# A filter and two feed-forward layers in one kernel: a VectorE split placed behind the right gated product, first products in other slots, longer fetch lead

### Which function is being tuned?

```python
def _attn_ref(x, filt_r, filt_i):            # x: 4 x 3008 x 256
    X = np.fft.rfft(x, axis=1)
    Y = X * (filt_r + 1j * filt_i)[None, :, :]
    return np.fft.irfft(Y, n=x.shape[1], axis=1).astype(np.float32)

def _moe_ref(x, w_in, w_out):                # 12032 tokens, 256 -> 2048 -> 256
    r = np.maximum(x @ w_in, 0.0)
    return ((r * r) @ w_out).astype(np.float32)

def _moe2_ref(x, w_gate, w_val, w_out):      # 12032 tokens, 256 -> 1536 -> 256
    g = x @ w_gate
    silu = g * (1.0 / (1.0 + np.exp(-g)))
    return (silu * (x @ w_val) @ w_out).astype(np.float32)
```

### What was edited?

In steps without a fourth slot (the odd ones from 12 on, and steps 3 to 11) the low half that belongs to slot 2 is no longer made ahead of `right_val`, but after `right_val` and the right gated product of that step, ahead of the left gated product. In steps 3 to 11 the two output products stand in slots 1 and 2 in place of 0 and 1. A b_in fetch is issued five steps ahead, early in its step's list, where the buffer's last reader stands at least six steps before its next, in place of only the first three fetches; the others stay at two steps.

```diff
+        def early_fetch(g):
+            turn = S4_TURN[g]
+            at = sorted(S4_STEPS)
+            return turn < B_IN or at[turn - B_IN] <= at[turn] - 6
...
-            return [g for m, g in S4_STEPS.items() if m == n + (5 if S4_TURN[g] < B_IN else 2)]
+            return [g for m, g in S4_STEPS.items() if m == n + (5 if early_fetch(g) else 2)]
...
         def slots_of(s):
-            return [] if s < 3 else [0, 1] if s < NF2 else [0, 1, 2, 3] if s % 2 == 0 else [0, 1, 2]
+            return [] if s < 3 else [1, 2] if s < NF2 else [0, 1, 2, 3] if s % 2 == 0 else [0, 1, 2]
...
 SyncE, step n of the first layer:
                 for g in fetch_at(n):
-                    if S4_TURN[g] < B_IN:
+                    if early_fetch(g):
                         load_b(g)
...
                 for g in fetch_at(n):
-                    if S4_TURN[g] >= B_IN:
+                    if not early_fetch(g):
                         load_b(g)
...
 VectorE, step s of the second layer:
-                    for n in ahead(s - 1, 3, LEAD - 1):
+                    for n in ahead(s - 1, 3 if (s - 1, 3) in SLOTS or s == 3 else 2, LEAD - 1):
                         low_d(n)
                     quad_gated(s - 1, 0)
...
-                for j in (1, 2):
+                for j in (1, 2) if (s, 3) in SLOTS else (1,):
                     for n in ahead(s, j, LEAD - 1):
                         low_d(n)
...
                 right_val(s)
                 quad_gated(s, 1)
-            for n in ahead(QUADS - 1, 3, LEAD - 1):
+            for n in ahead(QUADS - 1, 2, LEAD - 1):
                 low_d(n)
             quad_gated(QUADS - 1, 0)
```

### What did one profiled run look like?

The page is one execution under the profiler, slowest core; times in us unless marked ns, Lnnn a source line. Parts: engine busy times, 40 slices in busy tenths (PEclk is TensorE's granted clock), DMA queues, the critical chain, the costliest instruction groups (busy, mean ns, idle before and its releaser), DMA issues.

```text
span 2279.1 us, 32166 instructions
## 1 busy us (share of the span) xinstructions
PE 2232.0 (98%) x10245; PEld 1822.5 (80%) x10245; DVE 1681.2 (74%) x2446; ACT 1438.8 (63%) x2610; POOL 848.7 (37%) x773
## 2 busy tenths in 40 slices
PE   9999999999999999999999999999999999999997
PEld 6788888888888888888787778777777787787786
DVE  6667776655687778777665787887877878878877
ACT  5666776654566666666555566666666666665665
POOL 3112222211011221110113665756656657557535
PEclk9999999999999999999999999999999999999999
DMA  9756676655112212210115434444444444444442
GB/s 285 221 159 188 184 216 210 217 161 161 36 54 88 100 67 81 94 52 18 38 63 208 158 136 153 161 135 151 144 153 149 143 143 160 144 153 143 146 150 77
DMA packets 128697, 313.44 MB, mean 138 GB/s; under 512 B 15036, under 2 KB 52124, under 8 KB 128528
## 3 DMA queue, kind: packets, MB, share of 16 engines
q1 hardware_dynamic: 114624, 275.84, 36.5%
q0 software_dynamic: 13904, 35.55, 4.9%
HBM read 240.81 MB, written 70.52 MB: 137 GB/s over the span
## 4 chain that ended last, share of the span: by engine, by line
PE 73%; DVE 14%; issue 7%; ACT 5%; DMA 1%; DVEq 0%; POOL 0%; ACTq 0%; SPq 0%; POOLq 0%
PE psum L1923 24%; PE psum L1925 23%; PE psum L1924 23%; DVE g_lo L1531 6%; DVE g_full L1679 3%; PE psum L2053 2%; ACT g_hi L1171 1%; DVE d_full L1736 1%; DVE psum L1728 1%; ACT prod L1286 1%; DMA B_here_scratch<-b_out 1%; DVE psum L1666 1%; DVE g_more L1759 1%; PE psum L1945 1%; ACT e_full L1171 1%
## 5 line engine op out<-in xcount | busy, mean ns | idle before, releaser
L1923 PE MATMUL psum<-zq_hi,up_w 128*128 128x512 f32 (+1 forms) x1008 | 395.1, 392 | 19.1 <-DVE d_full L1736 14.9
L1925 PE MATMUL psum<-zq_hi,up_w 128*128 128x512 f32 (+1 forms) x1008 | 388.4, 385 | 0.0
L1924 PE MATMUL psum<-zq_lo,up_w 128*128 128x512 f32 (+1 forms) x1008 | 388.3, 385 | 0.0
L1531 DVE TENSOR_TENSOR g_lo<-g_more,g_hi 128x512 fp32r<-128x512 f32 (+1 forms) x357 | 323.3, 921 | 0.2
L1923 PE MATMUL psum<-g_hi,m_hi 128*128 128x512 f32 (+1 forms) x768 | 302.4, 394 | 2.0 <-DVE z_raw L1712 0.7
L1925 PE MATMUL psum<-g_hi,m_lo 128*128 128x512 f32 (+1 forms) x768 | 296.6, 386 | 0.0
L1924 PE MATMUL psum<-g_lo,m_hi 128*128 128x512 f32 (+1 forms) x768 | 296.1, 385 | 0.0
L1171 ACT ACTIVATE g_hi<-g_full 128x512 fp32r<-128x512 f32 x224 | 141.7, 633 | 193.6 <-DVE g_full L1679 165.0
L1080 POOL TENSOR_TENSOR g_more<-g_more,g_more 128x512 f32<-128x512 f32 (+1 forms) x158 | 221.2, 1400 | 86.2 <-DVE g_lo L1531 73.7
L1923 PEld LDWEIGHTS psum<-zq_hi,up_w 128*128 128x128 f32 x1008 | 189.1, 188 | 79.8 <-DVE d_full L1736 31.2
L1696 DVE SCALAR_TENSOR_TENSOR prod<-psum,act_out 128x512 f32<-128x512 f32 (+1 forms) x160 | 106.1, 663 | 185.8 <-ACT act_out L1302 185.6
(11 more groups left out here) (166 smaller groups left out, 5017.4 us busy)
## 6 DMA issues: line engine op xcount, KB each, us to landing
up_w<-u_scratch SPq DMA_DIRECT2D x144, 896.0 KB, 4.6
filt_in<-filt SPq DMA_DIRECT2D x36, 512.0 KB, 4.8
zq_raw<-z_scratch SPq DMA_DIRECT2D x44, 256.0 KB, 5.1
out<-o SPq DMA_DIRECT2D x44, 256.0 KB, 5.8
x_in<-x SPq DMA_DIRECT2D x48, 192.0 KB, 4.6
A_scratch<-a_out SPq DMA_DIRECT2D x48, 192.0 KB, 2.3
a_in<-A_scratch SPq DMA_DIRECT2D x36, 256.0 KB, 3.0
B_scratch<-b_out SPq DMA_DIRECT2D x36, 256.0 KB, 2.1
```

The costliest lines, as they stand in the source:

```text
L1531: return nc.vector.tensor_tensor(dst, full, as_f32(hi), ALU.subtract)
L1923: nc.tensor.matmul(dst, wh, vh, start=start, stop=False, skip_group_check=True)
L1924: nc.tensor.matmul(dst, wh, vl, start=False, stop=False, skip_group_check=True)
L1925: return nc.tensor.matmul(dst, wl, vh, start=False, stop=stop, skip_group_check=True)
```

### How fast was the old version?

| | |
|---|---|
| profiled execution | 2280.87 us |
| its span | 2279.1 us |
| granted TensorE clock | 0.998 |
| TensorE (PE) busy | 2232.0 us, 98% |
| VectorE (DVE) busy | 1681.2 us, 74% |
| ScalarE (ACT) busy | 1438.8 us, 63% |
| GpSimd (POOL) busy | 848.7 us, 37% |
| TensorE share of the chain that ended last | 73% |
| VectorE share of that chain | 14% |

### Did it help?

Run time went down by 0.93%.

The changed kernel takes 2261.58 us (median of 5 runs, 2259.94 to 2262.07) against 2281.75 us for the kernel before in the runs taken with it: ratio 0.9907, 95% interval 0.9892 to 0.9921. That is 20 us, or 0.9%, faster. It was forecast to be faster, by 15.5 us; the time lies just under the stated range.

A forecast was written before the change was run, and what follows sets the result against it. The prediction took TensorE to bound the second layer, stopping only for late operands, most expensively the right value. Sum: 2284.5 - 14 (split move) - 1 (first steps' slots) - 0.5 (b_in fetch), about 2269 us, range 2262 to 2281.

The forecast's parts named there:

- The mechanism: Second layer, odd steps: VectorE's low half of slot 2 delays right_val for p4; moving it starts right_val about a microsecond earlier.
- the b_in fetch: b_in fetch waits, 2.2 us in one place, possibly a fetch already with long lead: nothing to 2 us, 0.5 in the sum.
- 33 stops for the right value: Second layer, p4 of odd steps: 33 waits for d_full, 14.9 us idle, worth about 20 us, most expected back.
- the forecast's idle time plus 0.16: Each TensorE stop before p4 costs about 0.16 us more than its listed idle time: 0.68 us lost against 0.52.
- a quarter to a third of 20: Second layer: share of the gain returned through later left gated product and seed_right, and waits at p3 or even-step slots.
- The term of 14 us for the second layer: Second layer: net gain from moving the low half behind right_val, about 20 us less a quarter to a third.
- The first steps' slots: Steps 3 to 11: p3 gains one product of cover, p2 loses one; 1 us counted of 2.7 us of waits.
- The strongest way to slower: Moved half delays seed_right in 66 even steps, 0.4 us each: 26 us against 20 gained, 2291 us; chance of slower 0.06.
- The level: Whole kernel: the time before the change, 2284.5 us, from which the forecast's gains were subtracted.

### Why the kernel became faster, and where the forecast of 15.5 us fell short

**The main cause.** About 14 of the 20 us come from the split (the low half of an output product's operand) that VectorE no longer does ahead of the right value in steps with three output products. The right value is VectorE's sum that TensorE's product p4 reads; while it was late, TensorE stood still. With that move alone the kernel took 2266.0 us against 2280.5, ratio 0.994 (0.9926 to 0.9953), and TensorE's waits for the right value fell from 33 (14.9 us) to 12 (6.8 us). With the split put only one place back, between the right value and the right gated product, the same 12 waits were left and the ratio was 0.9949. So the right value's place in VectorE's order is what TensorE was waiting for.

**The mechanism was forecast rightly.** The forecast said that VectorE was busy with a low half when p7, the last up product of a step, was done, that the right value therefore came late for p4, and that the low half's own product stood far enough off to bear the move. After the change VectorE idles 0.53 us ahead of the right value in one such step (1795.46), and p4 starts without a gap.

**The step that failed: the b_in fetch.** TensorE waited once, for 2.2 us, for b_in, the rows that SyncE fetches for a job of the filter's last stage (s4). The forecast allowed nothing to 2 us for the longer lead and put 0.5 us into the sum, since the wait might be for one of the first three fetches, which had the long lead already. It was for the fourth, the first with the short lead. With the longer lead alone the kernel took 2276.2 us against 2280.5, ratio 0.9981 (0.9972 to 0.9990), about 4 us; with the long lead for the fourth fetch only, the same. With 4.3 us in place of 0.5 the sum would have been 2265 us, inside the range. The term was mis-sized twice over. The timeline would have told which fetch it was: the fourth s4 job starts at 98.62 behind a fetch issued at 92.87. And the wait costs more than its idle time: in the three profiled kernels without it (the full change, the longer lead alone, the one fetch alone) the third and fifth s4 jobs are 15.7 to 15.9 us apart; in the three with it they are 19.5 (split between right value and right gated product), 19.65 (the kernel before) and 21.2 us (split move alone) apart. So 3.8 to 5.5 us are lost for 2.0 to 2.3 us of idle time.

The rest is the clock. Behind the wait the 512-column matmuls of the kernel before start 0.42 to 0.43 us apart (99.53, 99.95, 100.37, 100.80), where 0.23 is usual, and the granted clock of the stretch from 100 to 105 us is 0.69; with the split alone it is 0.50, which is the 1.2 GHz level, half of 2.4. With the fetch early it is 1.00. Read microsecond by microsecond, the clock of the kernel before is 1.00 up to 99 us, 0.86 in the next, 0.50 from 100 to 103, 0.93 in the next and 1.00 again from 104. The Trainium skill ("TensorE: Matmul & The Clock Gate", section "What's actually happening") says that half clock is the default state and that activity releases it; its table of states has these two levels. The rows agree: between 1.00 and 0.50 there are values only in a stretch in which the clock falls or rises.

**Two steps that were wrong and offset each other.** The forecast laid all 33 stops for the right value to steps with three output products, where the split stands ahead of it. Put beside the steps, 11 of the 33 (6.1 us) belong to block 6 of each pair but the first, a step with four output products that the change doesn't touch, and they are all still there. One more (0.65 us) is in the layer's last step, where the right value itself waits for TensorE; it is still there too. One of block 6 after the change (start us, us, engine, line, operation, idle before):

```profile
1769.98 0.69 DVE L1786 TENSOR_TENSOR o<-psum,o 128x512 f32<-128x512 f32 x1
1770.59 1.37 DVE L1537 TENSOR_TENSOR g_lo<-g_more,g_hi 128x512 fp32r<-128x512 f32 x1
1771.88 1.78 DVE L1537 TENSOR_TENSOR g_lo<-g,g_hi 128x512 fp32r<-128x512 f32 x1
1773.58 0.68 DVE L1793 TENSOR_TENSOR o<-psum,o 128x512 f32<-128x512 f32 x1
1774.18 0.67 DVE L1742 TENSOR_TENSOR d_full<-psum,e_full 128x512 f32<-128x512 f32 x1
...
1774.91 0.50 PE L1929 MATMUL psum<-zq_hi,up_w 128*128 128x512 f32 x1 [0.56 <-DVE d_full L1742]
1775.25 0.39 PE L1930 MATMUL psum<-zq_lo,up_w 128*128 128x512 f32 x1
```

There two sums of the output (L1786 and L1793) stand in VectorE's order beside two slow splits, all ahead of the right value, and VectorE has no idle time among them. That these make the stop was not tested by moving them. So 21 stops went, not 33. On the other side a stop is dearer than the forecast's idle time plus 0.16: the matmul behind it starts 0.34 us later (1774.91 to 1775.25) in place of 0.23, so it is idle plus about 0.27. The 21 stops that went had 8.0 us of idle time (14.9 less 6.9), which with 21 x 0.27 = 5.7 makes 13.7 us; the layer gained 14.3. The waits for low halves that came back cost 0.8 us and six times 0.27, 2.4 us, where a quarter to a third of 20 was forecast. That leaves 11.3 us, and 3.0 to be covered. Most of it lies in gaps that the list of waits doesn't name: taken from start to start of the matmuls, those beyond the usual spacing add up to 14.5 us in the layer before and to 11.7 after (14.6 in the two other kernels that leave the layer as it was). The term of 14 us for the second layer came out right by luck: too many stops were counted, and too much was taken off for what returns.

**The first steps' slots.** One microsecond was forecast for placing the output products of steps 3 to 11 in slots 1 and 2 in place of 0 and 1. From right value to right value six of these steps take 6.43 to 6.46 us in place of 6.52 to 6.55, and one takes 6.46 in place of 6.90 (6.85 to 6.90 in the five profiled kernels with the old slots): about 1.0 us in seven steps, as forecast. In the trace shown one other step gives 0.46 us of it back behind a wait for ScalarE, whose length (0.4 to 1.4 us) differs between executions of any of these kernels. No run had this part alone. The ratios of the other two parts multiply to 0.9921, at the edge of the full change's interval (0.9892 to 0.9921), so the times leave room for it and don't show it.

**The strongest way to slower did not come.** It had the moved split push the next step's sum past its cover in 66 steps, 26 us. TensorE's waits for that sum went down, from 6 (2.7 us) to 4 (2.1 us).

**The level.** The forecast of 2269 us lay 7.4 us above the 2261.58 measured. It stood on 2284.5 us, a median of three runs, while the kernel before took 2281.75 us over the runs taken with the changed one. So 2.7 of the 7.4 us are the level from which it started, and 4.7 the gain that it left out. Over 21 later runs the kernel before took 2280.5 us.

### What carries over to other kernels?

Where two engines hand over in order, look at what stands ahead of the awaited instruction in the other engine's program order, and move what is needed last behind it; and put each stop beside its step before counting it, since stops of one name may stand in steps that the change doesn't touch. A single DMA wait in a busy stretch is to be traced to its issue, and priced with the matmuls behind it at their lower clock, not by its idle time alone; here 2.0 to 2.3 us of idle time cost 3.8 to 5.5. A stop of TensorE costs more than the idle time that the list shows, here some 0.27 us each.

### What did the runs show of the hardware?

A wait of 2.0 to 2.3 us in otherwise busy TensorE work brought the granted clock down to between 0.50 and 0.77 in the stretch from 100 to 105 us, in each of the three profiled kernels that had it, and it was 1.00 in the three that had not.

A split of 128x512 takes VectorE 0.68 us at one time and 1.77 us at another. In the kernel before, the one of 1.77 us at 1808.41 runs while GpSimd adds two tiles (start us, us, engine, line, operation):

```profile
1808.11 1.53 POOL L1080 TENSOR_TENSOR t<-g_more,g_more 128x512 f32<-128x512 f32 x1 [0.17 <-POOL g_more L1080]
...
1809.78 1.53 POOL L1080 TENSOR_TENSOR g_more<-g_more,g_more 128x512 f32<-128x512 f32 x1
```

while right_val, which reads one operand from PSUM, takes 0.68 us at 1810.11 beside the second of these. Soon after it, with no GpSimd instruction beside it, a split is short:

```profile
1812.54 0.68 DVE L1531 TENSOR_TENSOR g_lo<-g_more,g_hi 128x512 fp32r<-128x512 f32 x1
```

The timeline of the second layer of the kernel before shows 335 splits of this size singly. The 98 with no GpSimd instruction beside them took 0.68 or 0.69 us; the other 237 took 0.67 to 1.81 us, 144 of them over 0.8. Right_val of this size took 0.67 to 0.69 us in all 132 cases. The Trainium skill ("VectorE: DVE Perf Modes", section "Two Vector instructions with no wait between them") says that an operation with two SBUF tensor inputs reads the second one through an interface shared with GpSimd. The rows agree, but no run here took GpSimd's work away, so it was not tested that this is the cause.
